# Moving the rounding of the activation tile from VectorE to ScalarE in a rational layer, with the next tile's cubic ahead of the low part

### Which function is being tuned?

```python
def _moe2_ref(x, w_in, w_out, a, b):
    h = x @ w_in
    h2 = h * h
    h3 = h2 * h
    P = a[0] + a[1] * h + a[2] * h2 + a[3] * h3
    Q = 1.0 + np.abs(b[0]) * np.abs(h) + np.abs(b[1]) * h2
    g = P / (Q + 1e-06)
    return (g @ w_out).astype(np.float32)
```

### What does the change do?

ScalarE computes the high part (`high_hidden`), as a multiplication by -1 from PSUM into the fp32r tile, in place of VectorE. On ScalarE it stands between the first passes of the next tile and that tile's Ln and Exp. The work of VectorE on a tile is cut in three (`cubic`, `quotient`, `low_hidden`), and the cubic of the next tile comes before the low part of this one. The semaphore `t2_free`, for which ScalarE waits before it overwrites the temporaries, is now raised by the quotient, and TensorE waits for a new one, `hid2_ready`, raised by the low part. On VectorE the loop over blocks is unrolled.

```diff
--- before.py
+++ after.py
@@ -243,6 +243,7 @@
         ln_ready = sem("ln_ready")
         r_ready = sem("r_ready")
         hid2_ready = sem("hid2_ready")
+        hi2_ready = sem("hi2_ready")
         y2_part = sem("y2_part")
         y2_copied = sem("y2_copied")
         out_done = sem("out_done")
@@ -655,6 +656,12 @@
                 nc.scalar.activation(tmp[:, 0, u], tmp[:, 0, u], ACT.Exp, bias=float(np.log(LN_SCALE)),
                                      scale=-1.0).then_inc(r_ready, 1)
 
+            def high_hidden(b, s, u):
+                m = b * FT2 + s
+                act.wait_ge(t2_free, m + 3)
+                act.wait_ge(w_o_free, m + (N1 + 1))
+                nc.scalar.mul(hid[:, u, HI], p_bank(u), -1.0).then_inc(hi2_ready, 1)
+
             def y2_out(b):
                 for m in range(NT):
                     if m < NT - 1:
@@ -676,10 +683,12 @@
             cut_high2_out(0)
             y1_high(NBLK - 1)
             rational_starts(0, 1, 1)
+            high_hidden(0, 0, 0)
             first_reciprocal(0, 1, 1)
             cut_high2(3)
             rational_starts(0, 2, 0)
             cut_high2_out(1)
+            high_hidden(0, 1, 1)
             first_reciprocal(0, 2, 0)
             act.wait_ge(w2o_in[1], 16)
             act.wait_ge(w2o_in[2], 16)
@@ -689,21 +698,27 @@
                     cut_high2(j * 2 + u)
                     rational_starts(0, j * 2 + (u - 1), 1 - u)
                     cut_high2_out(j * 2 + (u - 2))
+                    high_hidden(0, j * 2 + (u - 2), u)
                     first_reciprocal(0, j * 2 + (u - 1), 1 - u)
             rational_starts(0, FT2 - 1, 1)
             cut_high2_out(FT2 - 2)
+            high_hidden(0, FT2 - 2, 0)
             first_reciprocal(0, FT2 - 1, 1)
             cut_high2_out(FT2 - 1)
             for b in range(1, NBLK):
                 rational_starts(b, 0, 0)
+                high_hidden(b - 1, FT2 - 1, 1)
                 first_reciprocal(b, 0, 0)
                 y2_out(b - 1)
                 with act.Fori(0, FT2 // 2 - 1) as j:
                     for u in range(2):
                         rational_starts(b, j * 2 + (u + 1), 1 - u)
+                        high_hidden(b, j * 2 + u, u)
                         first_reciprocal(b, j * 2 + (u + 1), 1 - u)
                 rational_starts(b, FT2 - 1, 1)
+                high_hidden(b, FT2 - 2, 0)
                 first_reciprocal(b, FT2 - 1, 1)
+            high_hidden(NBLK - 1, FT2 - 1, 1)
             y2_out(NBLK - 1)
 
         @block.vector
@@ -847,46 +862,56 @@
 
             C1 = NBLK * FT1
 
-            def hidden2(b, s, u):
+            def cubic(b, s, u):
                 m = b * FT2 + s
-                c = m * 5 + C1
-                r, d, h = tmp[:, 0, u], tmp[:, 1, u], h2_bank(u)
-                p1, p = tmp[:, 2, u], p_bank(u)
+                p1, h = tmp[:, 2, u], h2_bank(u)
                 dve.wait_ge(p1_ready, m + 1)
                 nc.vector.tensor_tensor(p1, h, p1, ALU.mult).then_inc(chain, 1)
-                dve.wait_ge(chain, c + 1)
-                nc.vector.scalar_tensor_tensor(out=p, in0=p1, scalar=coef[:, 1:2], in1=h, op0=ALU.add,
+                dve.wait_ge(chain, m * 3 + (C1 + 1))
+                nc.vector.scalar_tensor_tensor(out=p_bank(u), in0=p1, scalar=coef[:, 1:2], in1=h, op0=ALU.add,
                                                op1=ALU.mult).then_inc(h2_free, 1)
+
+            def quotient(b, s, u):
+                m = b * FT2 + s
+                r, d, p = tmp[:, 0, u], tmp[:, 1, u], p_bank(u)
                 dve.wait_ge(r_ready, m + 1)
                 nc.vector.scalar_tensor_tensor(out=d, in0=d, scalar=Q0, in1=r, op0=ALU.add,
                                                op1=ALU.mult).then_inc(chain, 1)
-                dve.wait_ge(chain, c + 2)
+                dve.wait_ge(chain, m * 3 + (C1 + 2))
                 nc.vector.scalar_tensor_tensor(out=d, in0=d, scalar=-2.0, in1=r, op0=ALU.add,
                                                op1=ALU.mult).then_inc(chain, 1)
-                dve.wait_ge(chain, c + 3)
+                dve.wait_ge(chain, m * 3 + (C1 + 3))
                 dve.wait_ge(h2_free, m + 3)
                 nc.vector.scalar_tensor_tensor(out=p, in0=p, scalar=coef[:, 0:1], in1=d, op0=ALU.add,
-                                               op1=ALU.mult).then_inc(chain, 1)
-                dve.wait_ge(chain, c + 4)
-                dve.wait_ge(w_o_free, m + (NBLK * FT1 + 1))
-                nc.vector.tensor_scalar(hid[:, u, HI], p, -1.0, None, ALU.mult).then_inc(chain, 1)
-                dve.wait_ge(chain, c + 5)
-                nc.vector.scalar_tensor_tensor(out=hid[:, u, LO], in0=p, scalar=-1.0,
+                                               op1=ALU.mult).then_inc(t2_free, 1)
+
+            def low_hidden(b, s, u):
+                m = b * FT2 + s
+                dve.wait_ge(hi2_ready, m + 1)
+                nc.vector.scalar_tensor_tensor(out=hid[:, u, LO], in0=p_bank(u), scalar=-1.0,
                                                in1=hid[:, u, HI].bitcast(F32), op0=ALU.mult,
-                                               op1=ALU.subtract).then_inc(t2_free, 1)
-
-            hidden2(0, 0, 0)
+                                               op1=ALU.subtract).then_inc(hid2_ready, 1)
+
+            cubic(0, 0, 0)
+            quotient(0, 0, 0)
             y1_low(NBLK - 1)
-            hidden2(0, 1, 1)
-            with dve.Fori(0, NBLK - 1) as b:
+            cubic(0, 1, 1)
+            low_hidden(0, 0, 0)
+            quotient(0, 1, 1)
+            for b in range(NBLK):
                 with dve.Fori(1, FT2 // 2) as j:
                     for u in range(2):
-                        hidden2(b, j * 2 + u, u)
-                for u in range(2):
-                    hidden2(b + 1, u, u)
-            with dve.Fori(1, FT2 // 2) as j:
-                for u in range(2):
-                    hidden2(NBLK - 1, j * 2 + u, u)
+                        cubic(b, j * 2 + u, u)
+                        low_hidden(b, j * 2 + (u - 1), 1 - u)
+                        quotient(b, j * 2 + u, u)
+                if b + 1 < NBLK:
+                    cubic(b + 1, 0, 0)
+                    low_hidden(b, FT2 - 1, 1)
+                    quotient(b + 1, 0, 0)
+                    cubic(b + 1, 1, 1)
+                    low_hidden(b + 1, 0, 0)
+                    quotient(b + 1, 1, 1)
+            low_hidden(NBLK - 1, FT2 - 1, 1)
 
         @block.tensor
         def _(pe):
@@ -1075,7 +1100,7 @@
                 m = b * FT2 + s
                 if b == 0:
                     pe.wait_ge(w_o_lo, s + (NBLK * FT1 + 1))
-                pe.wait_ge(t2_free, m + 3)
+                pe.wait_ge(hid2_ready, m + 1)
                 wh = w2o_high[:, s * DM:(s + 1) * DM]
                 wl = w2o_low[:, s * DM:(s + 1) * DM]
                 for t in range(NT):
```

### What did one profiled run look like?

One profiled execution on the slowest core, in us unless ns is written; L12 is line 12 of the kernel. 1 busy time (PEld: TensorE's weight loads), 2 busy tenths in 40 slices (PEclk: granted clock), 3 DMA queues, 4 the chain that ended last, 5 costly groups with the idle time before them and its releaser, 6 DMA issues.

```text
span 708.1 us, 9816 instructions
## 1 busy us (share of the span) xinstructions
PE 656.4 (93%) x3288; PEld 521.5 (74%) x3288; DVE 446.5 (63%) x629; ACT 334.9 (47%) x657; POOL 295.0 (42%) x237
## 2 busy tenths in 40 slices
PE   5788889999999999999999989999999999999985
PEld 3576677888888888888888867777777777777763
DVE  5588775222234222243222399999999999899995
ACT  4487464223223223232223387776665555655552
POOL 5244354444444444444444467776422222222220
PEclk9999999999999999999999999999999999999999
DMA  7779478300000000000000500000100000100001
GB/s 203 168 227 242 117 205 302 145 0 0 0 0 1 0 0 0 0 0 0 0 0 0 207 1 0 1 1 0 60 0 1 0 1 0 60 1 0 1 0 59
DMA packets 44906, 35.50 MB, mean 50 GB/s; under 512 B 19792, under 2 KB 38224, under 8 KB 44368
## 3 DMA queue, kind: packets, MB, share of 16 engines
q1 hardware_dynamic: 44880, 35.13, 16.2%
HBM read 31.98 MB, written 3.15 MB: 50 GB/s over the span
## 4 chain that ended last, share of the span: by engine, by line
PE 44%; DVE 25%; issue 19%; ACT 4%; POOL 3%; DMA 2%; DVEq 1%; POOLq 0%; SPq 0%; ACTq 0%
PE psum L1006 9%; PE psum L1007 9%; PE psum L1008 9%; DVE arena L864 7%; PE psum L979 4%; PE psum L980 4%; PE psum L981 4%; DVE psum L868 3%; DVE hid L872 3%; DVE arena L861 3%; DVE arena L856 3%; POOL arena L501 2%; ACT arena L561 2%; DMA raw<-in_moe_w_out 2%; DVE top L751 2%
## 5 line engine op out<-in xcount | busy, mean ns | idle before, releaser
L793 DVE TENSOR_TENSOR arena<-psum,arena 128x512 f32<-128x512 f32 x36 | 24.9, 691 | 189.7 <-PE psum L1008 189.7
L501 POOL TENSOR_TENSOR arena<-arena 128x512 f32<-128x512 f32 x48 | 71.6, 1492 | 167.9 <-ACT arena L643 167.8
L445 POOL TENSOR_TENSOR w_in<-raw,w_in 128x1024 fp32r<-128x1024 f32 x36 | 86.4, 2400 | 71.8 <-ACT w_in L553 71.8
L1006 PE MATMUL psum<-xh,w_in 128*128 (+1 forms) x288 | 112.6, 391 | 0.9 <-POOL w_in L445 0.9
L1008 PE MATMUL psum<-xh,w_in 128*128 (+1 forms) x288 | 112.1, 389 | 0.0
L1007 PE MATMUL psum<-xl,w_in 128*128 (+1 forms) x288 | 112.1, 389 | 0.0
L1086 PE MATMUL psum<-w2o_high,hid 128*128 128x512 f32 x192 | 79.8, 416 | 23.3 <-DVE hid L874 21.9
L595 ACT CAST w_o<-raw 128x512 fp32r (+1 forms) x36 | 22.3, 623 | 126.8 <-PE psum L981 126.2
L445 POOL TENSOR_TENSOR w_o<-raw,w_o 128x512 fp32r<-128x512 f32 x36 | 46.4, 1291 | 85.6 <-ACT w_o L595 85.6
L1069 PE MATMUL psum<-xh,w2i_high 128*128 128x512 f32 x192 | 74.9, 390 | 2.0 <-DVE psum L858 2.0
L864 DVE SCALAR_TENSOR_TENSOR arena<-arena 128x512 f32<-128x512 f32 x48 | 75.2, 1566 | 1.7
(11 more groups left out here) (92 smaller groups left out, 1253.8 us busy)
## 6 DMA issues: line engine op xcount, KB each, us to landing
raw<-in_moe_w_out SPq DMA_DIRECT2D x2, 3072.0 KB, 12.0
arena<-in_v SPq DMA_DIRECT2D x24, 192.0 KB, 3.9
arena<-in_moe_w_in SPq DMA_DIRECT2D x1, 4096.0 KB, 14.2
raw<-in_moe_w_gate SPq DMA_DIRECT2D x4, 768.0 KB, 5.8
raw<-in_moe_w_val SPq DMA_DIRECT2D x4, 768.0 KB, 5.9
out<-y SPq DMA_DIRECT2D x12, 256.0 KB, 2.1
raw<-in_q SPq DMA_DIRECT2D x5, 512.0 KB, 4.1
raw<-in_v SPq DMA_DIRECT2D x4, 512.0 KB, 4.5
```

Of the source, the lines that this page charges most:

```text
L445: nc.gpsimd.tensor_tensor(dst[LO], src, dst[HI].bitcast(F32), ALU.subtract).then_inc(lo_done, 1)
L501: nc.gpsimd.tensor_tensor(tmp[:, 1, u], tmp[:, 1, u], tmp[:, 0, u], ALU.mult).then_inc(d_ready, 1)
L1006: mm(bank, wh, xh[:, m, tok], start=(m == 0), stop=False)
```

### How fast was the old version?

| | |
|---|---|
| median of three runs | 707.29 us (706.8 to 710.34) |
| the profiled execution: its own time, its span | 710.25 us, 708.1 us |
| busy over the span: PE, DVE, ACT, POOL | 93%, 63%, 47%, 42% |
| rational layer, 556 to 580 us (24 us, block 1): PE, DVE, ACT, POOL busy | 22.53, 22.58, 12.97, 6.06 us |
| first block, 460 to 484 us: PE, DVE, ACT, POOL busy | 22.28, 22.58, 17.00, 17.53 us |
| granted clock of TensorE, both stretches | 1.00 |
| mean of one Abs pass of ScalarE (L641) | 598 ns |

### What was predicted before the run?

The prediction took TensorE to replace VectorE as the bound of the rational layer. Its terms, 32 gained less 2 in the first block and 5 at the borders, made 25 us saved: 682 us, range 675 to 692.

### What happened to the run time?

Change in run time: -3.6%.

The changed kernel takes 683.22 us (median of four runs, 681.92 to 683.62) against 708.07 us for the kernel before, run beside it: a ratio of 0.9643, 95% interval 0.9613 to 0.9672. The time fell by 24.9 us; 682 us was predicted, in a range of 675 to 692.

A forecast was written before the change was run, and what follows sets the result against it.

The forecast's parts named there:

- TensorE needs 5.44 us a tile, and 48 tiles give 32 us: Rational layer: TensorE becomes the bound, saving 6.12 - 5.44 = 0.68 us for each of 48 tiles, 32 us.
- The slow refining step would go: VectorE's second Newton step, 1.67 us beside GpSimd's product against 0.69 for others, should shorten because the product would start afterwards.
- The rounding's 0.9 us off VectorE: Moving the 0.69 us rounding and its hand-over, some 0.9 us, leaves VectorE at most 5.2 us a tile.
- A ring from quotient over rounding, Ln and Exp to the next quotient: Dependency loop through VectorE and ScalarE: about 4.5 us, and 5.5 only if the slow Newton step stays.
- The first block loses perhaps 2 us of its gain: In block 0 ScalarE also cuts weights, 4.3 us of work a tile, now 5; perhaps 2 us of gain lost.
- At the two borders TensorE waits 2.5 us each: Block borders: tile 0's high part queues behind ScalarE's passes, its low part behind the next cubic; 5 us lost.
- The ends give or take 1 us: Allowance for the ends: 1 us either way, not counted in the 25 us sum.
- The engines might fall into line and take 7.3 us a tile: Rival: VectorE and ScalarE hand-overs stop neighbouring tiles overlapping; about 7.3 us a tile, kernel 764 us; chance of slower 0.03.

### Why was the prediction right, and where its reasons were incomplete?

The main cause of the gain: VectorE stopped being the bound of the rational layer and TensorE took over, at 5.44 us a tile in place of 6.12. What had made VectorE the bound was less the rounding than a collision with GpSimd: one refining step (two operands in SBUF) took 1.67 us in place of 0.69 because GpSimd's product of two tiles, also in SBUF, ran at that moment. With the kernel before left as it is and that product cut to 8 columns, the time was 675.3 us against 708.2, more than the 24.9 us of the change. With the product whole, VectorE in the new order and the rounding still on VectorE, the step took 0.69 us and the tile 5.44 us in blocks 1 and 2.

The Trainium skill says in "SBUF — State Buffer", section "Who interferes with whom", that a VectorE instruction with two SBUF inputs and a GpSimd instruction that reads SBUF contend for a shared read interface, and calls the contention for the ports that the two share an exclusive lock. The traces agree in the main: GpSimd's product ran from 556.80 to 558.32 us in the kernel before, the refining step that was issued at 557.19 ended at 558.86, 0.54 us after the product, and not at 557.88. A step of 0.69 us that waited for the very end of the product would have ended 0.15 us later still.

Point by point:

- *TensorE needs 5.44 us a tile, and 48 tiles give 32 us.* Right. The tile is 5.44 us in all three blocks after the change, and in blocks 1 and 2 of every experiment but the one with the signal alone. The kernel with the narrow product, which has no wait at the borders, came out 32.9 us faster. That this meets the 32 so closely is partly chance: in the traces its three parts of the layer gained 9.8, 10.2 and 14.1 us, where 16 tiles at 0.68 give 10.9.
- *The slow refining step would go, since the product would start after it.* It went (0.69 us), but the reason was only half seen. The product follows Abs; Abs followed VectorE's low part in the kernel before (by its signal) and follows TensorE's new h in the changed one, and that h comes behind an earlier low part. Where the product meets VectorE is decided by all of these. The new signal alone, without the new order and with the rounding on VectorE, put it on the other refining step (1.69 us) and cost 9.3 us. The new order with the rounding still on VectorE, and the rounding on ScalarE in the old order, each cleared it in blocks 1 and 2.
- *The rounding's 0.9 us off VectorE is what makes room.* Not needed in blocks 1 and 2: seven steps without a collision are 6.12 - 0.97 = 5.15 us, less than TensorE's 5.44 (the kernel with the narrow product shows 5.14 to 5.15 in block 1, where VectorE catches up), and with the rounding put back on VectorE in the changed kernel the tile there stayed at 5.44 us. It counts in block 0, where GpSimd also cuts weights and meets a refining step in most tiles: 5.8 us a tile with the rounding on VectorE in the new order, 5.44 without, although every second tile there still has a refining step of 1.80 us. VectorE's order counts there too: with the rounding on ScalarE and the old order a tile takes 7.05 us. The prediction, which names the order only as a cost at the borders, missed this. Where the rounding stands counts at the ends and borders too. With the rounding put back the kernel took 694.8 us, with the rounding alone moved 701.2, with both 683.2.
- *A ring from quotient over rounding, Ln and Exp to the next quotient takes about 4.5 us, less than TensorE's tile.* Right. The quotient takes 0.76 us, from the rounding to the next refining step it is 2.17 us, from there to the next quotient 1.56. For the other 0.95 us of a tile the rounding stands behind ScalarE's first passes.
- *The first block loses perhaps 2 us of its gain, since ScalarE cuts weights there.* The gain was 8.1 us in the traces, 16 x 0.68 = 10.9 less 2.8, so the size is near. But the place is another: the steady tiles lose nothing, while at the start of the layer TensorE now waits 3.72 us at once (before: 1.45 and 1.54 us), and its next six matmuls follow at 0.42 to 0.56 us in place of 0.23, with 1.3 us lost. Where the remaining 0.7 us went stays open.
- *At the two borders TensorE waits 2.5 us each.* It waits 2.08 us each, for the reason given: the rounding of tile 0 stands behind the copies of results and three passes on ScalarE. With the rounding ahead of the copies and the low part ahead of the next cubic the kernel took 679.1 us; the waits fell to 1.02 us. A lower clock behind the first border, 1.7 us, was not in the sum. Nor was it that the kernel before crossed its borders faster than its steady pace, by 0.6 us each: two tiles there took 11.6 us in place of 12.24, and both refining steps 0.68 and 0.69 us, since the product did not run beside them.
- *The ends give or take 1 us.* This term was too small, and it fell to the good side. From border 2 to the end the gain is 12.3 us in the traces, where 10.9 less the border's 2.08 and 0.6 is 8.2. In the last tiles TensorE has no new h to make. In the kernel before it waited for VectorE 1.76, 2.37 and 2.13 us and ended at a lower clock (0.69 from 700 to 704 us); in the changed kernel these waits are 0.41 and 0.52 us. How much of these 4 us belongs to that one execution, which was 2.2 us above the median, stays open.
- *The engines might fall into line and take 7.3 us a tile.* This did not happen in the changed kernel. Its nearest relative is block 0 with the rounding alone moved, 7.05 us a tile: two slow refining steps (1.78 and 1.67 us), and only 0.74 us of waiting for the rounding.
- The signal from the quotient, a part of the change that looks like an earlier release, carries nothing that can be measured: with the signal given by the low part again, the changed kernel took 682.4 us.

So the total came out within 1.2 us. The main term, TensorE's 5.44 us for VectorE's 6.12, was right: of the two reasons given for it, the slow step that goes is the one that counts in blocks 1 and 2, and the rounding counts in block 0. That the rest met the forecast so closely is luck. The start of the layer and the borders, with the clock behind them, cost more than the sum allowed, and the end of the layer gave some 4 us, of which the sum had at most 1.

### What carries over to other kernels?

When an instruction of VectorE is much longer in the kernel than its equals (1.67 us for 0.69), look at which GpSimd instruction overlaps it before moving work to another engine: the excess (0.97 us a tile) can be larger than the work to be moved. Such an overlap is fixed in phase by the semaphores and does not average out, so that an earlier release can make it worse (708 to 718 us) as well as better. After shifting work between engines, look at the places where the steady order breaks: in the changed kernel TensorE waited 3.72 us at the start of the layer and 2.08 us at each border. And test the order of the work apart from its place: with the rounding on ScalarE, VectorE's new order alone was worth some 19 us (701.2 to 682.4), all of it in the first block, where GpSimd also cuts weights.

### What did the runs show of the hardware?

TensorE's granted clock fell behind some waits of a few microseconds, and not behind others of the same length. In the changed kernel, in stretches of 4 us (columns as above, the clock is the third number from the end), behind the wait of 2.08 us at the first border:

```profile
504.00:508.00 4.00, 3.09 (x9) 2.46 (x10) 3.90 (x7) 3.58 (x7) 1.28 (x1) 0.73 0.00 0
508.00:512.00 4.00, 4.00 (x16) 3.23 (x16) 3.07 (x5) 0.86 (x2) 0.00 (x0) 0.84 0.01 2
```

That is a part of each stretch at the lower of the two levels (1.2 GHz): matmuls there start 0.43 us apart and not 0.23. It comes to 4 x 0.27 + 4 x 0.16 = 1.7 us lost. Behind the second border's wait, also 2.08 us, the clock stayed at 1.00, and so it did behind both of these waits in the changed kernel with the signal put back, so that it fell once in four times. With the rounding put back on VectorE the border waits were 2.81 us, and the clock fell behind both (0.59 and 0.57 over 4 us). In the kernel before, whose waits in the layer's steady part were under 0.5 us and at its start 1.5, it stayed at 1.00 until the end, where it was 0.69 from 700 to 704 us behind waits of 2.37 and 2.13 us. With the rounding alone moved, a wait of about 1.4 us in nearly every tile of block 0 left it at 1.00.

Of a refining step of VectorE and an instruction of GpSimd that overlap, the one that was issued second is the longer one. In the kernel before, the product was issued while the first refining step ran and took 1.52 us in place of 1.30, and the second refining step, issued while the product ran, took 1.67 in place of 0.69. With the signal alone changed the product came first, kept its 1.29 us, and the step took 1.69. In block 0 of the changed kernel the two are issued within 0.04 us of each other, and the order changes from tile to tile: once GpSimd 1.29 and VectorE 1.80 us (475.25, 475.29), once VectorE 0.69 and GpSimd 1.84 us (480.73, 480.74).
